# Attention slots in the second phase of a tile, weight passes in the first, and the weight split off GpSimd

**Profiler page.** The page is one execution under the profiler, slowest core; times in us unless marked ns, Lnnn a source line. Parts: engine busy times, 40 slices in busy tenths (PEclk is TensorE's granted clock), DMA queues, the critical chain, the costliest instruction groups (busy, mean ns, idle before and its releaser), DMA issues.

```text
span 951.5 us, 17699 instructions
## 1 busy us (share of the span) xinstructions
PE 898.1 (94%) x6637; PEld 594.0 (62%) x6637; DVE 553.9 (58%) x1252; ACT 408.9 (43%) x1203; POOL 206.2 (22%) x187
## 2 busy tenths in 40 slices
PE   6778895898899999999999999999999999999998
PEld 4556674676677777777777776546455465554553
DVE  5899675559758466584674567617436265173450
ACT  4566335527426336174272525317145063260440
POOL 5585812105444102141011074000000000000000
PEclk9989898999999999999999999999999999999999
DMA  9801145441221101210000040000000000000000
GB/s 266 283 8 48 49 152 172 142 131 51 90 65 52 30 11 52 64 51 28 15 2 1 1 178 1 12 23 1 14 20 0 22 11 11 22 0 22 12 1 34
DMA packets 26534, 51.10 MB, mean 54 GB/s; under 512 B 1952, under 2 KB 9312, under 8 KB 26464
## 3 DMA queue, kind: packets, MB, share of 16 engines
q1 hardware_dynamic: 26464, 50.16, 16.7%
HBM read 45.43 MB, written 4.72 MB: 53 GB/s over the span
## 4 chain that ended last, share of the span: by engine, by line
PE 80%; DVE 6%; issue 4%; ACT 3%; POOL 3%; DMA 3%; SPq 1%; ACTq 0%; DVEq 0%; POOLq 0%
PE psum L722 34%; PE psum L823 20%; PE psum L773 18%; PE psum L301 2%; PE psum L255 2%; DMA region<-in_w_in 2%; PE psum L275 1%; POOL x_all L605 1%; DVE g_words L759 1%; PE psum L248 1%; DMA x_all<-in_w_in 1%; PE psum L293 1%; ACT prob L354 1%; POOL region L609 1%; DVE stat L373 1%
## 5 line engine op out<-in xcount | busy, mean ns | idle before, releaser
L722 PE MATMUL psum<-xs_words,region 128*128 128x288 f16 (+1 forms) x2688 | 398.0, 306 | 20.2 <-DVE gs L749 17.6
L722 PEld LDWEIGHTS psum<-xs_words,region 128*128 128x128 f16 x2688 | 259.9, 99 | 140.8 <-DVE gs L749 16.9
L773 PE MATMUL psum<-g_words,region 128*128 128x288 f16 x1536 | 207.9, 291 | 4.6 <-DVE w_scl L560 3.1
L823 PE MATMUL psum<-region,g_words 128*128 128x512 f16 x864 | 188.3, 379 | 0.0
L773 PEld LDWEIGHTS psum<-g_words,region 128*128 128x128 f16 x1536 | 148.1, 99 | 45.8 <-DVE w_scl L560 3.3
L823 PEld LDWEIGHTS psum<-region,g_words 128*128 128x128 f16 x864 | 84.6, 98 | 100.2
L382 POOL TENSOR_TENSOR prob<-prob,stat 96x408 f32<-96x408 f32 (+1 forms) x80 | 63.6, 794 | 310.2 <-DVE stat L375 310.2
L804 DVE TENSOR_SCALAR region<-region 128x384 f32<-128x384 f32 x96 | 35.3, 368 | 128.0 <-ACT region L795 128.0
L732 ACT ACTIVATE act<-psum,x_scl 128x288 f32<-128x288 f32 x64 | 32.0, 500 | 148.9 <-PE psum L722 148.9
L795 ACT ACTIVATE region<-psum,x_scl 128x384 f32<-128x384 f32 x96 | 55.7, 580 | 72.8 <-PE psum L722 72.7
L832 ACT ACTIVATE region<-psum,x_scl 128x512 f32<-128x512 f32 x18 | 12.4, 687 | 165.7 <-PE psum L823 165.7
(11 more groups left out here) (86 smaller groups left out, 833.5 us busy)
## 6 DMA issues: line engine op xcount, KB each, us to landing
x_all<-in_w_out SPq DMA_DIRECT2D x16, 512.0 KB, 4.8
x_all<-in_w_in SPq DMA_DIRECT2D x16, 512.0 KB, 8.5
region<-in_w_out SPq DMA_DIRECT2D x10, 512.0 KB, 8.6
region<-in_v_win SPq DMA_DIRECT2D x16, 306.0 KB
region<-in_k_t SPq DMA_DIRECT2D x8, 582.0 KB, 6.8
region<-in_q_t SPq DMA_DIRECT2D x16, 288.0 KB, 5.0
out<-region SPq DMA_DIRECT2D x18, 256.0 KB, 2.0
region<-in_w_in SPq DMA_DIRECT2D x8, 512.0 KB, 16.2
```

Of the source, the lines that this page charges most:

```text
L722: mm = pe.matmul(dst, w[:, a, f // FG, c, P * (f % FG):P * (f % FG) + P], xs[:, b, c, :], start=(c == 0 and (a, b) == (0, 0)), stop=(c == ...
L773: mm = pe.matmul(dst, w_out1_parts[:, a, d, f, :], g1[:, b, f, :], start=(f == 0 and (a, b) == (0, 0)), stop=(f == FC - 1 and (a, b) == PA ...
L823: mm = pe.matmul(dst, g2[:, b, f, P * o:P * o + P], w_out2_parts[:, a, f, :], start=(f == 0 and (a, b) == (0, 0)), stop=(f == FC - 1 and ( ...
```

**Timings so far.**

- time, median of 3 runs: 953.21 us (951.1 to 954.44)
- the profiled execution's own time / its span: 953.58 us / 951.5 us
- busy: TensorE matmul, VectorE, ScalarE, GpSimd: 898.1, 553.9, 408.9, 206.2 us
- chain that ended last, share by engine: PE 80%, DVE 6%, issue 4%, ACT 3%, POOL 3%, DMA 3%
- granted clock of TensorE, mean: 0.984
- busy TensorE in 0 to 50, 50 to 100, 100 to 150 us: 35.0, 39.1, 47.9 us

**Task.**

```python
out_up = np.repeat(sm_attn(q_d, k_d, v_d), 4, axis=2)     # q_d, k_d, v_d: means over 4 positions
scores = np.where(np.abs(pos[:, None] - pos[None, :]) < 4, scale * q @ k.T, -1e9)
x = out_up + softmax(scores) @ v                          # (2304, 512) after joining the heads
h = x @ w_in1;  x = (h * sigmoid(h)) @ w_out1
h = x @ w_in2;  out = where(h > 0, h, exp(min(h, 0)) - 1) @ w_out2
```

**Patch.** Attention slots sit in the second phase alone, one whole slot at each of places 16 to 28. GpSimd splits no weights; ScalarE makes every high part and VectorE every low part. The searches for the greatest values of `w_in2` and `w_out2` stand in the first phases of tiles 1 and 2, on ScalarE, and the split of `w_in2` in those of tiles 3 and 4. The split of `w_out1` stays in tile 0, at places 14 to 26. ScalarE takes over the eviction of the output blocks of layer 1 and the high part of the token split. Ahead of tile 0 the greatest token value is found in four parts, some of it before the last slot, and 16 in place of 32 filler matmuls follow. Loads are put into the order of use (cut here, as are the renamed semaphores).

```diff
-        WARM_START, WARM_SLOT, WARM_SPLIT = 9, 0, 32
+        WARM_START, WARM_SLOT, WARM_SPLIT = 9, 0, 16
...
-        def pool_weight_split(pool, i, c):
...
-            done = 2 * (lo_count(i, c) - 1)
-            pool.tensor_scalar(raw, raw, w_scl[:, i, WSCALE:WSCALE + 1], None, ALU.mult).then_inc(w_pool_steps, 1)
-            pool.wait_ge(w_pool_steps, done + 1)
-            pool.tensor_copy(hi, raw).then_inc(w_pool_steps, 1)
-            pool.wait_ge(w_pool_steps, done + 2)
-            pool.tensor_tensor(slot_chunk(half_words(i, 1, c)), raw, hi, ALU.subtract).then_inc(w_lo[1], 1)
...
-        SEEN1_AT, TOP1_AT, SPREAD1_AT = [0, 2, 4, 6], 8, 11
-        SEEN2_AT, TOP2_AT, SPREAD2_AT = [2, 5, 8, 11], 12, 15
-        SEEN3_AT, TOP3_AT, SPREAD3_AT = [15, 18, 21, 24], 26, 2
-        SPLIT0_AT, SPLIT1_AT, SPLIT2_AT = [-1, -1, 2, 5], [12, 14, 17, 20], [4, 10, 16, 22]
-        TOP_AT = {(0, TOP1_AT): 1, (1, TOP2_AT): 2, (1, TOP3_AT): 3}
-        SPREAD_AT = {(0, SPREAD1_AT): 1, (1, SPREAD2_AT): 2, (2, SPREAD3_AT): 3}
...
+        HI0_AT, LO0_AT = [None] * 4 + [0, 2, 4, 6], [None] * 2 + [0, 2, 4, 6, 8, 10]
+        SEEN1_AT, TOP1_AT, SPREAD1_AT = [None, 1, 3, 5, 7, 8, 10, 9], 11, 13
+        SPLIT1_AT = [14, 15, 17, 18, 20, 22, 24, 26]
+        SEEN_AT, TOP_AT, SPREAD_AT = [0, 2, 4, 6, 8, 10, 12, 14], 18, 2
+        SPLIT2_AT = [1, 5, 9, 13]
...
+            if t == 0 and place in SEEN1_AT:
+                yield 1, SEEN1_AT.index(place)
+            if t in (1, 2) and place in SEEN_AT:
+                yield t + 1, SEEN_AT.index(place)
...
+            if t == 0 and place in SPLIT1_AT:
+                yield 1, SPLIT1_AT.index(place)
+            if t in (3, 4) and place in SPLIT2_AT:
+                yield 2, SPLIT2_AT.index(place) + HALF_CH * (t - 3)
...
-        def dve_split(dve, layer, n, t, bank=h_bank1[0], first=False):
+        def dve_first_max(dve, n):
+            cs, ts, steps = FIRST_PARTS[n]
+            dve.wait_ge(o_used, steps)
+            dve.tensor_reduce(x_col(XPART + n), x_all[:, cs, ts], AX.XY, ALU.max,
+                              apply_absolute_value=True).then_inc(x_parts, 1)
+        def dve_tokens_max(dve, layer, t):
+            T = TILE1 if layer == 0 else TILE2
+            dve.tensor_reduce(x_col(XMAX), x_all[:, :, bass.ds(T * t, T)], AX.XY, ALU.max,
+                              apply_absolute_value=True).then_inc(x_max, 1)
+        def dve_split(dve, layer, n, t, bank=h_bank1[0]):
...
-            dve.tensor_reduce(x_col(XMAX), src, AX.XY, ALU.max,
-                              apply_absolute_value=True).then_inc(x_max, 1)
-            if first:
-                dve_weight_scale(dve, 0)
...
             for j, cs in enumerate(XS_PIECES):
-                dve.tensor_scalar(xs[:, 0, cs], src[:, cs], x_col(XSCALE), None, ALU.mult).then_inc(x_hi, 1)
                 dve.wait_ge(x_hi, 2 * n + j + 1)
                 dve.scalar_tensor_tensor(out=xs[:, 1, cs], in0=src[:, cs], scalar=x_col(XSCALE),
                                          in1=xs[:, 0, cs], op0=ALU.mult, op1=ALU.subtract).then_inc(xs_ready, 1)
+        def act_split(act, layer, n, t):
+            T, xs = (TILE1, xs1) if layer == 0 else (TILE2, xs2)
+            src = x_all[:, :, bass.ds(T * t, T)]
+            act.wait_ge(x_scale_steps, NSCALE * n + 3)
+            for cs in XS_PIECES:
+                act.activation(xs[:, 0, cs], src[:, cs], ACT.Copy, scale=x_col(XSCALE)).then_inc(x_hi, 1)
...
-        def dve_out1(dve, t, d):
-            dve.wait_ge(y_ready, KC * t + d + 1)
-            dve.tensor_scalar(x_all[:, d, bass.ds(TILE1 * t, TILE1)], psum[:, y_bank1[d % 2], 0:TILE1],
-                              x_col(YNOW), None, ALU.mult).then_inc(y_used, 1)
+        def act_out1(act, t, d):
+            act.wait_ge(y_ready, KC * t + d + 1)
+            act.activation(x_all[:, d, bass.ds(TILE1 * t, TILE1)], psum[:, y_bank1[d % 2], 0:TILE1],
+                           ACT.Copy, scale=x_col(YNOW)).then_inc(y_used, 1)
...
-        MAX_SLOT = {0: 5, 2: 7, 4: 9, 6: 11}
-        SUM_SLOT = {1: 6, 3: 8, 5: 10, 7: 11}
-        PLACE0 = 1
-        def slots_in(attention, place):
-            k, half = (place - PLACE0) // 2, (place - PLACE0) % 2
-            return [(k, (half,))] if attention and 0 <= k < SLOTS else []
+        MAX_SLOT = {0: 7, 2: 8, 4: 9, 6: 10}
+        SUM_SLOT = {1: 7, 3: 8, 5: 9, 7: 11}
+        def slots_in(attention, place, t=None):
+            if not attention:
+                return []
+            k = place - FC
+            return [(k, BOTH)] if 0 <= k < SLOTS else []
...
+                if t == 1:
+                    for c in range(SLOTS2):
+                        sp.wait_ge(w_lo, lo_count(1, WCH - 1))
+                        load_raw(2, c)
+                if t in (1, 2):
+                    for c in range(SLOTS2, WCH):
+                        wait_seen(sp, t + 1, c - SLOTS2)
+                        load_raw(t + 1, c)
+                if t % 2 == 1:
+                    load_rows(u - 2, 0, 1)
+                    load_windows(u - 1, 1, 0)
+                    load_rows(u - 1, 1, 0)
+                    load_rows(u - 1, 1, 1)
+                load_qk(u, 0, hf, False)
...
+                if k == SLOTS - 1:
+                    pe_weight_spread(pe, 0)
                 slot_pe(pe, 0, k, SEG, first=True)
-            pe_weight_spread(pe, 0)
             pe_x_spread(pe, 0, y_bank1[0])
             pe_keep_warm(pe, WARM_SPLIT)
...
             for k in range(SLOTS):
+                if k == SLOTS - 1:
+                    dve_weight_top(dve, 0)
+                    dve_weight_scale(dve, 0)
                 slot_dve(dve, 0, k, SEG, first=True)
+                if k == SLOTS - 2:
+                    for n in range(3):
+                        dve_first_max(dve, n)
                 for c in range(WCH):
                     if MAX_SLOT.get(c) == k:
                         dve_weight_max(dve, 0, c)
-            dve_weight_top(dve, 0)
-            dve.wait_ge(o_used, SEG)
-            dve_split(dve, 0, 0, 0, y_bank1[0], first=True)
-            dve_weights_at(dve, 0, -1)
+            dve_first_max(dve, 3)
+            dve.wait_ge(x_parts, len(FIRST_PARTS))
+            dve.tensor_reduce(x_col(XMAX), x_scl[:, XPART:XPART + len(FIRST_PARTS)], AX.X,
+                              ALU.max).then_inc(x_max, 1)
+            dve_weight_lo(dve, 0, 0)
+            dve_split(dve, 0, 0, 0, y_bank1[0])
+            dve_weight_lo(dve, 0, 1)
...
-                for d in range(2):
-                    places(4 * d, 4 * d + 4)
-                    dve_out1(dve, t, d)
-                places(8, 16)
+                places(0, 16)
                 dve.wait_ge(o_used, STEPS * (2 * t + 4))
+                dve_tokens_max(dve, 0, t + 1)
                 dve_split(dve, 0, t + 1, t + 1)
-                for d in range(2, KC):
-                    dve_out1(dve, t, d)
...
-                dve_weight_lo(dve, 3, 2 * d)
+            for c in range(WCH):
+                dve_weight_lo(dve, 3, c)
...
-            act_weights_at(act, 0, -1)
+            for c in range(2):
+                act_weight_hi(act, 0, c)
+            act_weight_sum(act, 1, 0)
+            act_split(act, 0, 0, 0)
+            for c in range(2, HI0_AT.count(None)):
+                act_weight_hi(act, 0, c)
...
+                    if place in (FC + 5, FC + 10, FC + 15):
+                        act_out1(act, t, (place - FC) // 5 - 1)
+                    for k, half in slots_in(attention, place, t):
                         slot_act(act, 2 * t + 2, k, SEG, half)
                     act_weights_at(act, n, place)
+                act_split(act, 0 if attention else 1, t + 1, t + 1 if attention else 0)
+                act_out1(act, t, KC - 1)
...
-            for c in range(0, WCH, 2):
+            for c in range(WCH):
                 act_weight_hi(act, 3, c)
...
+                if not last:
+                    act_split(act, 1, t + NT1 + 1, t + 1)
...
-            pool_weights_at(pool, 0, -1)
-            pool.wait_ge(o_used, STEPS * DUOS)
-            for c in range(1, WCH, 2):
-                pool_weight_split(pool, 3, c)
```

More of the change, by code:

```diff
@@ L145, in gated_kernel @@
         WALL, WEXP, WSCALE, WREC = range(4)
-        x_scl = sb("x_scl", [P, 9])
-        XMAX, XALL, XEXP, XREC, XSCALE, HINV, YINV, GSCL, YNOW = range(9)
+        x_scl = sb("x_scl", [P, 13])
+        XMAX, XALL, XEXP, XREC, XSCALE, HINV, YINV, GSCL, YNOW, XPART = range(10)
         psum = ctx.enter_context(nc.psum_tensor("psum", [P, 8, BANK], F32))
@@ L177, in gated_kernel @@
         o_used = sem("o_used")
-        w_seen = [sem("w_seen_even"), sem("w_seen_odd")]
+        w_seen_dve = sem("w_seen_dve")
+        w_seen_act = sem("w_seen_act")
         w_max_done = sem("w_max_done")
@@ L183, in gated_kernel @@
         w_hi = sem("w_hi")
-        w_pool_steps = sem("w_pool_steps")
-        w_lo = [sem("w_lo_even"), sem("w_lo_odd")]
+        w_lo = sem("w_lo")
+        x_parts = sem("x_parts")
```

(200 more changed lines are left out.)

9 lines of the change are left out of this document (5 added, 4 removed).

**Outcome.** Change in run time: +1.9%.

The changed kernel took 971.98 us (median, 966.77 to 975.39) against 953.83 us for the kernel before beside it: a ratio of 1.019, 95% interval 1.0136 to 1.0243. The interval lies wholly above 1, so it is slower, by 1.4% to 2.4%.

A forecast was written before the change was run, and what follows sets the result against it. The prediction took TensorE's order of work to bound the kernel, unevenly, with early tiles held up by other engines. Gains of 32 us less 16 us of losses, and perhaps a steadier clock, gave 936 us, range 916 to 958.

The forecast's parts named there:

- 32 us back in the early tiles and ahead of them: Tiles 0, 1 and 2 give back 9, 13 and 7 us, and the shorter path ahead of tile 0 gives 3.
- 16 us lost: About 14 us in seven tiles at the wait for the greatest token value, and 2 us at w_out2's later split.
- the spread: At place 28, TensorE waits for last values, eviction and reduction, now bare: about 2 us in each of seven tiles.
- a late tile at about 60 us: In a later stretch TensorE is busy for 49.84 of 50 us; a tile there was estimated at about 60 us.
- a whole slot per place is too tight: Rounds through four engines outlast their places by a microsecond: 13 us per tile in seven tiles, about 990 us; slower, chance 0.20.
- The 9 us of tile 0: Tile 0 of layer 1 gets 9 us back, though it keeps the most work beside TensorE.
- the amount of work on VectorE: Tile 0's second phase, with ten attention steps and sixteen split halves on two engines, may be set by VectorE; no size.
- Tiles 1 and 2: In layer 1, tile 1 gets 13 us back and tile 2 gets 7 us.
- ScalarE's eight sums: In a first phase of tile 1 or 2, eight sums of 1.05 us join ScalarE's work and fit beside TensorE.
- The path ahead of tile 0: The shorter path before layer 1's first tile gives 3 us back.
- the later split of `w_out2`: Splitting this weight later, on two engines, may cost 2 us more.
- The clock: Fewer TensorE stops may also keep the clock up; no separate size given.

**Why the prediction was wrong.**

The forecast was 936 us, faster: 32 us back in the early tiles and ahead of them, 16 us lost where TensorE waits for the greatest token value (the spread) and at the last weight split. The kernel took 971.98 us against 953.83 us, slower by 1.9%.

**The main cause.** Attention for one tile is a round of steps through TensorE, VectorE, ScalarE and GpSimd. Packed into half as many places, it can no longer absorb what else stands in program order among its steps. In tiles 1, 3 and 5 that is the averaging of queries and new keys on VectorE (2.0 us ahead of a reciprocal) and of values on GpSimd (2.2 us ahead of a normalising, in four slots, and waits for the values' loads, 11.8 us in the three tiles). Their second phases took 48.5 us where tiles 2 and 6 took 40.5. In the kernel before the same work stood among steps that had twice the places, and tiles 3 and 5 took no more than 0.3 us longer than tiles 4 and 6. With the averagings moved out of the slots, and the values' loads listed earlier, the ratio to the kernel before fell from 1.019 to 1.0045, about 14 of the 18 us, and tile 1's second phase came to 40.6 us. What of it is GpSimd's additions and what its waits for loads, no run separates; TensorE's longest stops in these tiles (3.30, 2.50 and 2.21 us) each follow a wait for a load (3.94, 2.37 and 2.03 us). The next causes are the bare wait for the greatest token value (with the matmul that spreads it one place later, 1.012, an interval that overlaps the changed kernel's) and the late split of `w_out2`; with all of it mended the kernel took 938.24 us against 950.23 us, a ratio of 0.9866.

**The step that failed.** The forecast put a late tile at about 60 us and charged it 2 us, for the spread alone; the other work between the packed attention steps it put at nothing. Tiles 3, 4 and 5 lost 13.0, 7.4 and 10.4 us. The forecast had named the way: "a whole slot per place is too tight, each step's round through four engines taking a microsecond longer than its place". It gave that a chance of 0.20 and put it in every tile. (Its price for it doesn't add up either: 13 us in seven tiles are 91, and 953 - 32 + 91 is 1012, not about 990.) The runs show that a bare slot is not too tight: after the averagings left, the second phases of tiles 1 and 2 took 40.6 and 40.4 us at the full clock. What didn't fit was the other work listed between the steps. The busy shares hid it: VectorE was busy for 23.6 of 48.5 us in tile 3. That an engine stands at one listed instruction while work for the next lies ready shows in tile 0: VectorE was idle for 2.24 us ahead of a weight's low part, and the next scores lay ready for the last 1.1 us of it (their matmuls ended at 107.6 us, the low part began at 108.71). The Trainium skill, in "PSUM — Partial Sum Buffer", section "Engine vs sequencer instructions", states that the queues of ScalarE, VectorE and GpSimd are strict first in, first out; the trace agrees, with these 2.24 us.

A second cost was put at nothing: the split of `w_in2` moved into the first phases of tiles 3 and 4, which took 26.2 us each where tiles 5 and 6 took 23.5; in the chain of tile 3 four high parts on ScalarE, 1.04 us each, stand ahead of a gate. This stayed when the other three causes were mended (26.7 and 26.6 us, against 24.3 and 24.0).

**The 9 us of tile 0.** They did not come: 81.2 us before, 81.0 after. Its first phase fell from 45.2 to 29.6 us, its second grew from 36.0 to 51.4. The forecast thought that the amount of work on VectorE might set it. VectorE was busy for 29.3 us of that phase, and order alone changed it: with the spread one place later it took 47.7 us, and in the kernel with all three causes mended it fell from 47.8 to 42.6 when VectorE's low parts of `w_out1` stood one place behind ScalarE's high parts (the first phase grew by 1.2). There the whole tile took 73.5 us, 7.7 less than before the change. Its second phase still exceeds those of the other tiles by 3 to 4 us; that stays open.

**Tiles 1 and 2.** Forecast 13 and 7 us back, measured 6.2 and 5.5. The first phases do fit ScalarE's eight sums (23.7 and 24.0 us, TensorE without a stop in the windows). Tile 1 lost its difference to the averagings: with them moved it took 65.0 us, 13.4 less than before the change.

**The spread.** Forecast 2 us in each of seven tiles; the wait measured 1.85 us in each, 12.9 in all. This term was right, and its cause as well: with the spread one place later the wait was 1.9 us in all.

**The path ahead of tile 0 and w_out2.** Forecast 3 us back, measured 4.0; and 2 us lost to the later split of `w_out2`, measured 6.2 in layer 2. The second was mis-sized: in program order ScalarE's eight high parts stood behind its eviction of the last block, and TensorE waited 4.6 us for a gate of layer 2, which VectorE made behind the eight low parts that follow them. With the high parts ahead of that eviction the wait was 0.7 us and layer 2 took 379.2 us in place of 384.6.

**The clock.** The forecast hoped that fewer stops would keep the clock up. The stops moved into tiles that had run at the full clock: in the second phase of tile 5 the granted clock was 0.89, and TensorE was busy for 42.69 us where tile 6, at 1.00, needed 38.23 for the same matmuls. TensorE's busy time grew by 9.8 us on balance, of which the clock explains about half at most, by an estimate from the mean granted clocks: 0.979 over 973.6 us lacks 20.4 us of full speed, 0.984 over 951.5 us lacks 15.2, so 5.2 us more. The rest stays open (in tile 6, at the full clock in both kernels, TensorE was busy for 61.7 us against 61.0). With all three causes mended the granted clock was 0.998.

**What to carry to other kernels.**

Before packing a pipeline through several engines into fewer places, write down for each engine, in program order, all that stands between two of its steps, waits for loads included, and compare the round's slack with the longest of these pieces, not with the busy share. Work that depends on no recent step (averaging new inputs, one side of a split) belongs where the round doesn't run. A consumer that shares a place with its producer on another engine makes its engine stand still; one place later cost little here, where the data weren't needed yet (12.9 us of waits became 1.9, with 1.7 more at the starts of tiles).

**What the runs showed of the hardware.**

A stop of 2.5 us in tile 3 of the changed kernel was followed by twelve matmuls in 3.09 us, at a granted clock of 0.50, and the next two groups of twelve took 1.69 and 1.64 us, so the stop cost more than its length. Tile 4 shows the same behind a 1.85 us wait: 36 matmuls took 6.24 us, at a mean granted clock of 0.73, where they take 4.57 elsewhere. The same wait in tiles 1, 2 and 3 was followed by no such loss. What tells them apart wasn't tried.
